# Key scores of rounds 2 and 3 computed in the opening and kept in a scratch in memory

### Which function is being tuned?

```python
k_n = k / (np.linalg.norm(k, axis=-1, keepdims=True) + 1e-06)
for t in range(S):
    y[:, :, t] = np.einsum('bhd,bhde->bhe', q[:, :, t], state)
    v_old = np.einsum('bhde,bhd->bhe', state, kt)
    state = state + bt[:, :, :, None] * np.einsum('bhd,bhe->bhde', kt, vt - v_old)
...
x = y of all heads, 3072 tokens x 384
h = x @ w_in                                   # 384 x 2048
x = (np.maximum(h, 0) ** 2) @ w_out            # 2048 x 384
h = np.maximum(np.maximum(x @ w1, x @ w2), x @ w3)   # 384 x 768 each
out = h @ w_out2
```

### What does the change do?

The key scores of steps 4 to 7 (rounds 2 and 3) leave the interleaved part of `plan`. They are computed in the opening, behind those of step 3, each in banks 0 and 1. ScalarE copies each into a buffer that is not yet in use (`act` or `mt`) and stores it, 512 KB a step, to a new scratch in memory, `k_dram`. In rounds 1 and 2 a new point, "am", reloads the scores of the next round straight into `am`, in two loads. The loads of the keys for the opening and of the pieces of the weights stand in another order on SyncE's queue, and the first load of `qb` is issued from ScalarE's queue. The blank products of the opening become fewer: 1 for 2 in the middle of "T", 3 for 4 behind "V", none for 3 behind "Y" (each is two instructions in the trace).

```diff
@@ -34,6 +34,8 @@
+    k_dram = nc.dram_tensor("key_scores_scratch", [2, NJ, P, UJ * CK], F32, kind="Internal").ap()
@@ -151,6 +153,7 @@
         kk_p, kk_set = sem("kk_p"), sem("kk_set")
+        ke_set, st_k, ld_am = sem("ke_set"), [sem("st_k_even"), sem("st_k_odd")], sem("ld_am")
@@ -220,13 +223,17 @@
+        EARLY_ROUNDS = (2, 3)
+        FIRST_EARLY, N_EARLY = 4, 4
...
             if r:
-                out = [("X", r), ("T", r)]
-                out += [("K", 2 * r + 2), ("K", 2 * r + 3)] if more else []
-                if r == 1:
-                    out[1], out[2] = out[2], out[1]
+                if r + 1 in EARLY_ROUNDS:
+                    out = [("X", r), ("am", r + 1), ("T", r)]
+                else:
+                    out = [("X", r), ("T", r)]
+                    out += [("K", 2 * r + 2), ("K", 2 * r + 3)] if more else []
@@ -259,7 +266,8 @@
         EARLY, SWITCH = 0, 28
-        plan = [("K", 0), ("K", 1), ("root", 0), ("norm", 0), ("K", 2), ("Q", 0), ("K", 3)] + chain(0)
+        plan = [("K", 0), ("K", 1), ("root", 0), ("norm", 0), ("K", 2), ("Q", 0)]
+        plan += [("K", n) for n in range(3, FIRST_EARLY + N_EARLY)] + chain(0)
@@ -279,7 +287,7 @@
-        KA = [("K", 0)] + [w for w in plan if w[0] in "KQ" and w[1] >= 2 and w != ("K", 3)]
+        KA = [("K", 0)] + [w for w in plan if w[0] in "KQ" and w[1] >= 2 and w not in (("K", 3), ("K", 5), ("K", 7))]
@@ -290,6 +298,8 @@
             BANKS[point, 0] = (0, 1)
+        for n in range(FIRST_EARLY, FIRST_EARLY + N_EARLY):
+            BANKS["K", n] = (0, 1)
@@ -356,9 +366,10 @@
                     free["norm" if i > 0 else "inv", i, 0] = max(pe, ve) + 1.0
-                elif what == "K" and i % 2 == 1:
-                    todo += [("gather", i // 2, b, 1.9) for b in range(3)]
-                    free["gather", i // 2, 0] = pe + 1.6
+                elif what == "am" or what == "K" and i % 2 == 1 and i // 2 not in EARLY_ROUNDS:
+                    r = i if what == "am" else i // 2
+                    todo += [("gather", r, b, 1.9) for b in range(3)]
+                    free["gather", r, 0] = pe + (7.0 if what == "am" else 1.6)
@@ -378,6 +389,10 @@
+            if what == "K" and n >= FIRST_EARLY:
+                if n < FIRST_EARLY + N_EARLY:
+                    return [(ke_set, 2 * (n - FIRST_EARLY) + half + 1)]
+                return [(kk_set, 2 * (n - N_EARLY) + half + 1)]
@@ -489,7 +504,6 @@
             transposed(ka, k_t, 0, ld_ka)
-            transposed(qb[:, 1], k_t, 1, ld_k1)
@@ -497,20 +511,46 @@
             ka_load(1)
-            for n in range(NW):
+            def w_load(n):
...
+            def early_kb(n):
+                sp.wait_ge(kq_p, 4)
+                if n > 3:
+                    sp.wait_ge(kk_p, 4 * n - 4)
+                transposed(kb, k_t, n, ld_kb)
+            def am_load(r):
+                for j in range(NJ):
+                    sp.wait_ge(x_p, 4 * r)
+                    sp.wait_ge(gb_set, N_GB * r)
+                    sp.wait_ge(st_k[j], 16 * (r - 1))
+                    sp.dma_start(am[:, UJ * j:UJ * j + UJ, :].rearrange("p u c -> p (u c)"),
+                                 k_dram[r - EARLY_ROUNDS[0], j]).then_inc(ld_am, 16)
+            for n in range(KM):
+                w_load(n)
...
             qb_load(1)
-            sp.wait_ge(kq_p, 4)
-            transposed(kb, k_t, 3, ld_kb)
+            early_kb(3)
+            ka_load(2)
+            w_load(KM)
+            w_load(KM + 1)
+            early_kb(5)
+            ka_load(3)
+            w_load(KM + 2)
+            early_kb(7)
+            w_load(KM + 3)
             for what, i in plan:
-                if (what, i) in KA_AT and 1 <= KA_AT[what, i] < len(KA) - 1:
+                if (what, i) in KA_AT and 3 <= KA_AT[what, i] < len(KA) - 1:
                     ka_load(KA_AT[what, i] + 1)
-                if what == "K" and i == 3:
-                    sp.wait_ge(kk_p, 16)
+                if what == "K" and i == 7:
+                    sp.wait_ge(kk_p, 32)
                     kb_load(1)
+                elif what == "am":
+                    am_load(i)
@@ -617,6 +657,17 @@
+            def early_scores(n):
+                stage = (act[:, :, :].rearrange("p i c -> p (i c)"), mt[:, :, :, :].rearrange("p g n t -> p (g n t)"))[n % 2]
+                if n >= FIRST_EARLY + 2:
+                    ae.wait_ge(st_k[n % 2], 16)
+                for g in range(NG):
+                    ae.wait_ge(kk_p, 4 * n + 2 * g + 2)
+                    copy(stage[:, NP * CK * g:NP * CK * (g + 1)], BANKS["K", n][g][:, :]).then_inc(ke_set, 1)
+                ae.wait_ge(ke_set, 2 * (n - FIRST_EARLY) + 2)
+                nc.scalar.dma_start(k_dram[n // 2 - EARLY_ROUNDS[0], n % 2], stage).then_inc(st_k[n % 2], 16)
@@ -679,6 +730,8 @@
                 ae.wait_ge(h_p, i + 1)
+                if i == 0:
+                    ae.wait_ge(st_k[0], 32)
@@ -710,6 +763,9 @@
+            for x in range(2):
+                nc.scalar.dma_start(qb[CK * x:CK * x + D, 1].rearrange("d g n t -> d (g n t)"),
+                                    k_t[0, x, :, 1].rearrange("d g n t -> d (g n t)")).then_inc(ld_k1, 16)
@@ -718,7 +774,9 @@
                             weights(n)
-                elif what == "K" and i >= 4:
+                            if n + 1 >= KM and n + 1 < NW:
+                                early_scores(FIRST_EARLY + n + 1 - KM)
+                elif what == "K" and i >= FIRST_EARLY + N_EARLY:
@@ -806,8 +864,10 @@
                         ve.wait_ge(kk_p, 8 * r + 8)
+                    elif r in EARLY_ROUNDS:
+                        ve.wait_ge(ld_am, 32 * (r - 1))
                     else:
-                        ve.wait_ge(kk_set, 4 * r + 4)
+                        ve.wait_ge(kk_set, 4 * r + 4 - 2 * N_EARLY)
@@ -968,6 +1028,8 @@
                     ve.wait_ge(y_p, 4 * s)
+                else:
+                    ve.wait_ge(st_k[1], 32)
@@ -1125,11 +1187,11 @@
                     pe.wait_ge(ld_k1, 32)
-                elif n == 3:
-                    pe.wait_ge(ld_kb, 64)
+                elif n in (3, 5, 7):
+                    pe.wait_ge(ld_kb, 16 * n + 16)
...
                     pe.wait_ge(ld_ka, 32 * KA_AT["K", n] + 32)
-                src, banks = {1: qb[:, 1], 3: kb}.get(n, ka), BANKS["K", n]
+                src, banks = {1: qb[:, 1], 3: kb, 5: kb, 7: kb}.get(n, ka), BANKS["K", n]
@@ -1141,7 +1203,7 @@
                 if s < 2:
-                    pe.wait_ge(ld_kb, 64 * s + 32)
+                    pe.wait_ge(ld_kb, 128 * s + 32)
@@ -1178,7 +1240,7 @@
                         free_bank((("Q", 0), 1))
-                        keep_busy(2, hid[0])
+                        keep_busy(1, hid[0])
@@ -1193,7 +1255,7 @@
                 free_banks("R", s)
-                pe.wait_ge(ld_kb, 32 * s + 64)
+                pe.wait_ge(ld_kb, 32 * s + 128)
@@ -1311,7 +1373,7 @@
-            OPENING_PAUSES = {"T": 4, "V": 4, "Y": 3}
+            OPENING_PAUSES = {"T": 4, "V": 3}
```

### Where does the old version spend its time?

The page is one execution under the profiler, slowest core; times in us unless marked ns, Lnnn a source line. Parts: engine busy times, 40 slices in busy tenths (PEclk is TensorE's granted clock), DMA queues, the critical chain, the costliest instruction groups (busy, mean ns, idle before and its releaser), DMA issues.

```text
span 885.7 us, 23143 instructions
## 1 busy us (share of the span) xinstructions
PE 853.8 (96%) x10270; PEld 728.8 (82%) x10270; DVE 433.3 (49%) x608; ACT 328.8 (37%) x579; POOL 189.5 (21%) x160
## 2 busy tenths in 40 slices
PE   4399999999999999999999999999999999999998
PEld 4389999888887888888888887888888888888887
DVE  6989967927692769176912102123332322323232
ACT  3354554554344444444443456532121212122111
POOL 1168712222231223122322225310000000000000
PEclk7679999999999999999999999999999999999999
DMA  9602536414341434143413172030020202010011
GB/s 294 194 20 65 128 101 192 125 37 119 115 147 54 109 102 152 54 106 104 153 38 82 38 248 108 1 107 1 5 67 1 72 0 73 1 36 1 11 26 36
DMA packets 49267, 73.59 MB, mean 83 GB/s; under 512 B 5520, under 2 KB 31504, under 8 KB 48784
## 3 DMA queue, kind: packets, MB, share of 16 engines
q1 hardware_dynamic: 49088, 72.01, 27.4%
q10 hardware_dynamic: 80, 0.10, 0.0%
HBM read 54.00 MB, written 18.09 MB: 81 GB/s over the span
## 4 chain that ended last, share of the span: by engine, by line
PE 91%; DVE 4%; DMA 2%; POOL 1%; ACT 1%; issue 1%; SPq 0%; POOLq 0%; ACTq 0%; DVEq 0%
PE att L1092 50%; PE acc L1092 41%; POOL act_lo L584 1%; DMA w_raw<-in_w 1%; DMA qb<-in_k_t 0%; DMA ka<-in_k_t 0%; DVE gb L817 0%; ACT act_hi L604 0%; DVE rw L927 0%; DVE rw L916 0%; DVE rw L921 0%; DVE tb L931 0%; DVE gb L852 0%; ACT am L604 0%; DVE tt L948 0%
## 5 line engine op out<-in xcount | busy, mean ns | idle before, releaser
L584 POOL TENSOR_TENSOR act_lo<-act,act_hi 128x512 fp32r<-128x512 f32 (+1 forms) x112 | 134.5, 1201 | 356.7 <-ACT act_hi L604 338.3
L604 ACT ACTIVATE act_hi<-act 128x512 fp32r<-128x512 f32 (+1 forms) x142 | 82.8, 583 | 209.2 <-DVE act L1078 118.4
L1078 DVE TENSOR_TENSOR act<-att,act 128x512 f32<-128x512 f32 x72 | 49.8, 692 | 177.9 <-PE att L1092 177.9
L1092 PE MATMUL acc<-act_hi,w_out_hi 128*128 128x512 f32 (+1 forms) x336 | 126.5, 377 | 2.0 <-POOL act_lo L584 0.9
L1092 PE MATMUL acc<-act_lo,w_out_hi 128*128 128x512 f32 (+1 forms) x336 | 120.9, 360 | 0.0
L1092 PE MATMUL acc<-act_hi,w_out_lo 128*128 128x512 f32 (+1 forms) x336 | 120.8, 360 | 0.0
L1092 PEld LDWEIGHTS acc<-act_hi,w_out_hi 128*128 128x128 f32 x336 | 63.3, 188 | 15.8 <-POOL act_lo L584 3.9
L1092 PEld LDWEIGHTS acc<-act_hi,w_out_lo 128*128 128x128 f32 x336 | 63.4, 189 | 9.8
L1092 PEld LDWEIGHTS acc<-act_lo,w_out_hi 128*128 128x128 f32 x336 | 63.5, 189 | 8.3
L687 ACT ACTIVATE act<-act 128x512 f32<-128x512 f32 (+1 forms) x112 | 63.9, 571 | 3.6
L1092 PE MATMUL att<-x_hi,w_lo 128*128 128x512 f32 x162 | 63.3, 391 | 0.0
(11 more groups left out here) (131 smaller groups left out, 1535.7 us busy)
## 6 DMA issues: line engine op xcount, KB each, us to landing
kb<-in_k_t SPq DMA_DIRECT2D x26, 192.0 KB, 3.5
qb<-in_q_t SPq DMA_DIRECT2D x24, 192.0 KB, 3.5
bv<-in_v_tok SPq DMA_DIRECT2D x12, 384.0 KB, 3.1
kn<-in_k_tok SPq DMA_DIRECT2D x12, 384.0 KB, 3.4
x_scratch<-x_out SPq DMA_DIRECT2D x6, 768.0 KB, 3.5
out<-x_out SPq DMA_DIRECT2D x47, 96.0 KB, 2.2
x_hi_scratch<-y_hi SPq DMA_DIRECT2D x44, 96.0 KB, 2.4
x_lo_scratch<-y_lo SPq DMA_DIRECT2D x44, 96.0 KB, 2.2
```

The lines of the kernel that those rows point to most:

```text
L584: nc.gpsimd.tensor_tensor(slot(act_lo, i), slot(act, i), slot(act_hi, i).bitcast(F32), ALU.subtract).then_inc(gl_set, 1)
L604: return nc.scalar.activation(dst, src, ACT.Copy, scale=scale)
L1078: nc.vector.tensor_tensor(a, hid2[(3 * i + j) % 4][:, :], a, ALU.max).then_inc(max_set, 1)
L1092: return nc.tensor.matmul(dst, lhsT, rhs, start=start, stop=stop)
```

### How fast was the old version?

| | before |
|---|---|
| device time, median of 3 | 891.43 us (891.15 to 892.34) |
| the profiled execution's own time | 887.52 us |
| its span in the profile | 885.7 us |
| PE busy | 853.8 us (96%) |
| DVE busy | 433.3 us (49%) |
| ACT busy | 328.8 us (37%) |
| POOL busy | 189.5 us (21%) |
| DMA moved | 73.59 MB, mean 83 GB/s |

### What did the forecast say?

TensorE was taken to bound the kernel nearly everywhere behind the opening, where it waits for VectorE's inversion. Gains of 4.65 + 0.3 + 0.7 less 0.5, about 5.2 us, gave 886.2 us, between 884.3 and 889.3 us.

### Did it help?

About level: a run takes 0.43% more time than it did.

The change made the kernel slower: 894.69 us (893.27 to 895.64, 8 runs) against 891.02 us (888.07 to 892.34, 8 runs) before, a ratio of 1.0043 with a 95% interval of 1.0029 to 1.0057. The forecast was 886.2 us.

A forecast was written before the change was run, and what follows sets the result against it.

The forecast's parts named there:

- the full stretch: Where TensorE is always busy behind the opening: removing four of eight steps of key scores was to save 4.65 us.
- switches between small and large products: In the full stretch: four fewer changes between product sizes were to save 0.3 us, called a guess.
- the reload: Rounds 1 and 2: 1 MB a round to load again, with room on the DMA engines at share 0.74.
- the end of the opening: Blank products ahead of "X" wait for step 7's banks until about 38.5 us instead of 37.80; "X" shifts about 0.5 us.
- idle time of 15.90 us: TensorE's waiting in the opening, until step 3's keys at 35.89 us: four steps of about 2 us each were to fit.
- The strongest way to slower: Loads and stores crowd, step 7 ends 5 us late, reloads stall VectorE: about 894 us; slower by over 0.2%: chance 0.06.
- Its other half: Round 2's gather: reloaded scores come late, so VectorE stalls in front of TensorE for another 3 us.
- the earlier first keys and the other blanks: In the opening: earlier first keys and fewer blank products other than those behind "Y" were to save 0.2 us.
- The fewer blank products: Opening, behind "Y": six blank instructions that took 0.94 us are left out, credited 0.5 us.

### Why was the prediction wrong?

**What was right: the full stretch.** The forecast took four steps of key scores out of the stretch where TensorE never rests and priced them at 4.65 us, half of the 9.3 us that eight steps were busy there, plus 0.3 us for switches between small and large products. From the first feed-forward product to the end the profiled time fell from 824.2 to 820.0 us, by 4.2 us. In the seven other kernels built from the changed one that kept the blank products ahead of "X", the first merge of round 0, it took 819.3 to 821.4 us. The 0.3 us is a guess that no run shows apart.

**What was right: the reload.** The reload of the stored scores in rounds 1 and 2 was said to find room on the DMA engines. With stores and reload left out, that stretch took 819.7 us, 0.3 us less.

**The step that failed: the end of the opening.** The prediction put the point at which ScalarE empties step 7's banks at "about 38.5 us instead of 37.80". It came at 49.2 us. From it the prediction had "X" about 0.5 us later, its one term against the gain; "X" came 12.6 us later. It named the two stores and the weights ahead of that point, but put the delay at 0.7 us. It had priced the four steps by their products, 2 us each in an idle time of 15.90 us, which holds (1.93 to 1.99 us each), and had not priced the landings. It had not followed one step after the other: each step's keys are loaded only when an earlier step has left the buffer, each copy waits for its products, each next product for the copy that frees its two banks, and step 7's copy for the store of step 5 out of the same staging buffer. Those landings took 6.40, 4.91 and 7.65 us, where the products took 2. The strongest way to slower that the prediction named, step 7 late and the opening held up, is what happened, but it was given 5 us, and slower as a whole a chance of 0.06; it was over 10 us. Its other half, late reloads for 3 us, did not happen. That its 894 us lies so near to the measured 894.69 us is luck.

**The main cause of the measured outcome.** The change put a serial chain of key load, product, bank copy and store in front of the first merge "X" of round 0. The point where the banks of step 7 are free and the blank products ahead of "X" begin, here called the release, comes 11.5 us later than before (49.26 against 37.80 us), the 16 blank products behind it run for 5.97 instead of 4.61 us, and "X" starts 12.6 us later; 1.5 us came back in this execution before the first feed-forward product, which came 11.1 us later. Against that stands the gain of 4.2 us, so the change cost 6.9 us in the two profiles; in the medians it cost 3.7 us.

That the order of this chain costs the time, and not the added bytes or products as such, is shown so. Leaving out all 2.1 MB of stores moved the release only from 49.26 to 48.79 us. Moving 3 MB of weights behind the keys, which let the DMA share from 30 to 40 us fall from 1.04 to 0.48, moved it only to 48.97 us. In each of them another link set the same time: key loads alone in the one, the store of step 5 in the other, which now ran beside those weights (DMA share 0.98 from 41.0 to 47.7 us). Loading four sets of keys early into buffers of their own gave 46.41 us, and so did a third staging buffer for step 7's scores (with a load of 384 KB moved from ahead of the keys); neither lowered the ratio. With no edit ahead of it the release still moved by 1.6 us from one profiled kernel to another, so of these runs only the larger moves count. With own buffers for four sets of keys, four staging buffers and the copies of the scores ahead of those of w_out, all at once, with the same bytes and the same products, it came at 43.66 us. Then the kernel was faster than the one before, at a ratio of 0.9970 (0.9943 to 0.9998), where the change had 1.0043 (1.0029 to 1.0057). With the first load of step 1's keys moved back to SyncE's queue too it was 40.81 us and 0.9954 (0.9926 to 0.9983). What holds the release 5.9 and 3.0 us behind its old place in these two is only seen, not tested: in the first, ScalarE's copy of the last piece of w_in, which took 20.88 us to land, and four steps that share two banks.

The Trainium skill, "DMA: Bandwidth & Descriptors", section "Anatomy of one DMA — SWDGE (gpsimd) path", gives a fit of about 2.0 us plus bytes over 436 GB/s for one transfer issued from GpSimd, another path than the one used here; an estimate from that page would be 3.2 us for a store of 512 KB. The trace has 7.65 us for the store of step 5 and 5.1 us as the median of the four (3.7 us for the shortest), at a DMA share of 1.02 from 40 to 50 us. Both lie well above that estimate, and the measurement decides.

**The start.** The prediction credited 0.2 us for the earlier first keys and the other blanks. The first product came later instead: 7.52 us against 4.70 us. With the keys of step 1 loaded from SyncE's queue again it started at 5.08 us, and at 5.03 us in the kernel that had this load put back as well as all links of the chain cut; in the six other kernels that load them from ScalarE's queue it started at 6.99 to 8.00 us. With the two first loads on two queues the keys of step 0 took 6.19 us from issue to landing, with both on one queue 3.75 us. "DMA: Bandwidth & Descriptors" of the Trainium skill, section "Queues, rings and completion order", says that each DMA engine takes turns between the queues that have work for it; these two landing times agree with it. The late start put the end of VectorE's inversion (`tx` ready) at 46.13 instead of 42.4 us. In the changed kernel no cost of that shows, since the chain ended later still (release 48.84 us with the load back, ratio 1.0048). With the chain cut the ratios were 0.9970 without and 0.9954 with the load back; their intervals overlap, so a gain is not proved there either.

**The fewer blank products.** Leaving out those behind the first result "Y" was credited 0.5 us. From "X" to the first feed-forward product it took 18.95 us before and 17.44 us after, but 17.8 to 20.3 us in six of the seven further kernels that kept the blank products ahead of "X" (20.95 us in the seventh, with w_out behind the keys, where ScalarE's copies of it stood in the way of the merge). That scatter is larger than the credit, and the old counts were not run with the rest of the change; this term stays open.

### What carries over to other kernels?

Idle time of an engine is not room for work until the whole path of that work has been walked: load into a buffer that must be free, product, copy out of the bank, store out of the staging buffer. Count the landings of transfers in series, each at what it takes at that time of the kernel, and not the products or the bytes. When a single repair does not move the end of such a chain, look in the trace for the link that took over before giving up the theory. And anything that the next stage waits for (here the banks that "X" uses) should not be the last thing that the added work gives back.

### What did the runs show of the hardware that was not expected?

- A second queue did not make the first loads faster: the keys of step 0 arrived for a start at 7.52 us with two queues and at 5.08 us with one. From 0 to 10 us the DMA engines moved 159 GB/s in the changed kernel, 180 GB/s with that one load put back and 199 GB/s before.
- Taking away the 16 blank products ahead of "X", which nothing reads, cost time: ratio 1.0123 (1.0087 to 1.0159) against 1.0043 with them, although the opening became 5.6 us shorter. TensorE then stalled up to 2.2 us with nothing shown to wait for. Stalls like it, of 2.27, 2.62 and 2.61 us, stand in the profiles of three other kernels (the one with the third staging buffer, and the two with all links of the chain cut), so they are not peculiar to this one. The cause is open. So is why single executions of the kernel before range from 886.6 to 894.0 us on one chip and from 887.5 to 897.3 us on another.
- The result product "Y" of round 0, the same 56 instructions, took 4.80 us in some profiled executions of these kernels and 7.63 us in others, with the granted clock from 60 to 70 us at 0.66 in the changed kernel and at 0.50 in the one with all links cut and the first load left as it was. One profile is therefore a poor witness for 3 us: the latter kernel's profiled run took 892.63 us, its median is 888.83 us.
